# Windowed attention into two MLPs: an opening loaded in smaller pieces, its first scores in three banks, weight splits and one addition moved to later steps

**Profiler page.** The page is one execution under the profiler, slowest core; times in us unless marked ns, Lnnn a source line. Parts: engine busy times, 40 slices in busy tenths (PEclk is TensorE's granted clock), DMA queues, the critical chain, the costliest instruction groups (busy, mean ns, idle before and its releaser), DMA issues.

```text
span 629.8 us, 10144 instructions
## 1 busy us (share of the span) xinstructions
PE 621.8 (99%) x3892; PEld 579.0 (92%) x3892; DVE 388.0 (62%) x840; ACT 276.7 (44%) x635; POOL 88.9 (14%) x92
## 2 busy tenths in 40 slices
PE   8999999999999999999999999999999999999998
PEld 7789999999999999998998988988988988988987
DVE  5896674577646588887277277276276376376342
ACT  6986765566445455552342332332332432432410
POOL 2653333323333332000000000000000000000000
PEclk9999999999999999999999999999999999999999
DMA  8814130123100010022102103003003003000012
GB/s 330 348 68 193 69 135 1 35 100 138 64 2 0 1 35 34 1 68 101 35 0 101 34 1 104 31 1 110 25 1 122 12 2 131 4 0 1 1 51 100
DMA packets 10704, 40.78 MB, mean 65 GB/s; under 512 B 1312, under 2 KB 1568, under 8 KB 9376
## 3 DMA queue, kind: packets, MB, share of 16 engines
q1 hardware_dynamic: 10656, 40.13, 17.7%
HBM read 37.77 MB, written 2.36 MB: 64 GB/s over the span
## 4 chain that ended last, share of the span: by engine, by line
PE 94%; ACT 1%; DVE 1%; DMA 1%; issue 1%; SPq 0%; POOL 0%; DVEq 0%; ACTq 0%
PE banks L1123 31%; PE banks L1099 28%; PE banks L1068 16%; PE banks L1048 15%; PE banks L1035 1%; DMA unit_in<-in_units 1%; PE banks L1009 1%; PE banks L1022 1%; ACT prob L498 1%; PE banks L1115 0%; DVE sp_l L734 0%; DVE prob L684 0%; ACT hid_hi L539 0%; ACT probT L507 0%; ACT sp_l L534 0%
## 5 line engine op out<-in xcount | busy, mean ns | idle before, releaser
L1123 PE MATMUL banks<-wb_hi,ehid_hi 128*128 128x512 f32 x284 | 110.5, 389 | 0.0
L1123 PE MATMUL banks<-wb_lo,ehid_hi 128*128 128x512 f32 x284 | 110.5, 389 | 0.0
L1123 PE MATMUL banks<-wb_hi,ehid_lo 128*128 128x512 f32 x284 | 110.5, 389 | 0.0
L431 POOL TENSOR_TENSOR sp_c<-sp_e,sp_c 128x384 f32<-128x384 f32 x48 | 63.6, 1324 | 135.3 <-DVE sp_c L720 135.3
L862 DVE SCALAR_TENSOR_TENSOR part<-banks,gate,part 128x512 f32<-128x512 f32 x62 | 46.6, 751 | 54.0 <-PE banks L1123 54.0
L1099 PE MATMUL banks<-T_lo,aop_hi 128*128 128x288 f32 x256 | 75.6, 295 | 0.0
L1099 PE MATMUL banks<-T_hi,aop_lo 128*128 128x288 f32 x256 | 75.6, 295 | 0.0
L1099 PE MATMUL banks<-T_hi,aop_hi 128*128 128x288 f32 x256 | 75.3, 294 | 0.0
L1068 PE MATMUL banks<-hid_hi,wb_hi 128*128 128x384 f32 x192 | 65.8, 342 | 0.8 <-DVE wb_lo L672 0.7
L1048 PE MATMUL banks<-xy_hi,wa_hi 128*128 128x384 f32 x192 | 66.3, 345 | 0.0
L1068 PE MATMUL banks<-hid_hi,wb_lo 128*128 128x384 f32 x192 | 64.3, 335 | 0.0
(11 more groups left out here) (106 smaller groups left out, 1247.5 us busy)
## 6 DMA issues: line engine op xcount, KB each, us to landing
unit_in<-in_units SPq DMA_DIRECT2D x8, 1024.0 KB, 6.3
raw_a<-in_w SPq DMA_DIRECT2D x16, 512.0 KB, 3.3
raw_b<-in_w SPq DMA_DIRECT2D x16, 512.0 KB, 3.3
raw_a<-in_w_in SPq DMA_DIRECT2D x8, 512.0 KB, 6.0
raw_b<-in_w_out SPq DMA_DIRECT2D x8, 512.0 KB, 4.2
part<-in_units SPq DMA_DIRECT2D x2, 1024.0 KB, 12.1
out_dram<-part SPq DMA_DIRECT2D x8, 256.0 KB, 2.0
unit_in<-in_units SPq DMA_DIRECT2D x2, 384.0 KB, 7.7
```

The lines of the kernel that those rows point to most:

```text
L431: pool.tensor_tensor(sp_c[:, s, :], sp_e[:, s, :], sp_c[:, s, :], ALU.subtract).then_inc(lost_done, 1)
L1123: m = pe.matmul(TOKEN_BANKS[T], ehid[x][:, i, P * T:P * T + P], wb[a][:, f, :], start=(i == 0 and j == 0), stop=(i == 3 and j == 2))
```

**Timings so far.**

- time, median of 3 runs: 631.67 us (631.52 to 632.1)
- the profiled execution's own time: 631.56 us
- its span: 629.8 us
- TensorE busy: 621.8 us (99%)
- VectorE busy: 388.0 us (62%)
- ScalarE busy: 276.7 us (44%)
- GpSimd busy: 88.9 us (14%)
- granted TensorE clock: 9 (90% or more of full speed) in all 40 slices

**Computes.**

```python
def _attn_ref(q, k, v):            # (2, 8, 576, 64) each
    scores = scale * np.matmul(q, k.transpose(0, 1, 3, 2))
    mask = (rel >= 0) & (rel < 64)             # rel = query position - key position
    scores = np.where(mask, scores, -1000000000.0)
    scores = scores - np.max(scores, axis=-1, keepdims=True)
    attn = np.exp(scores)
    attn = attn / (np.sum(attn, axis=-1, keepdims=True) + 1e-09)
    return np.matmul(attn, v)
def _moe_ref(x, w_in, w_out):      # 1152 tokens, 512 -> 2048 -> 512
    h = x @ w_in
    g = np.maximum(h, 0.0) + np.log1p(np.exp(-np.abs(h)))
    return g @ w_out
def _moe2_ref(x, domain_probs, w1, w2):   # 4 experts, 512 -> 1024 -> 512
    p = domain_probs / (domain_probs.sum(-1, keepdims=True) + 1e-09)
    for e in range(4):
        h = np.maximum(x @ w1[e], 0.0)
        out += p[:, e:e + 1] * (h @ w2[e])
```

**Change tried.** Queries and keys of units 0 to 3 are loaded unit by unit, each with a semaphore of its own; group 2 is loaded in two pieces, and its values come behind group 3. The three score windows of unit 0 go into three banks, and each can be masked as soon as it is there. The high parts of weight blocks 0 to 4 are made after units 5 to 9 (before: 4, 5, 7, 8, 9), and GpSimd's low parts follow them; those of blocks 2 and 3 wait for unit 9's normalisation, and, at step 0, GpSimd's work on the second weights and block 4 waits for unit 10's. Block 5 is split in step 2, block 6 in step 5, block 7 in step 6 (before: 3, 4, 5). On VectorE the last addition of the softplus of steps 0 to 2 stands behind the next step's masking.

```diff
--- before.py
+++ after.py
@@ -32,7 +32,8 @@
 N_WARM = 8
 SLOTS = 3
 EARLY = 2
-SPLIT_GROUPS = 2
+SPLIT_GROUPS = 3
+SINGLE = 4
 Q_COLS = 2 * 3 * P
 K_COLS = 2 * (UNIT + WIN)
 UNIT_QK = 3 * P + UNIT + WIN
@@ -210,6 +211,10 @@
         def score_bank(u):
             return ps_score[u % 2 if u < ALT_SCORED else 0]
 
+        def score_block(u, w):
+            bank = (score_bank(0), ps[1], ps[2])[w] if u == 0 else score_bank(u)
+            return bank[:, P * w:P * w + P]
+
         def pT_bank(u):
             return ps[3] if u < ALT_UNITS and u % 2 else ps_pT
 
@@ -240,14 +245,15 @@
         raw_a_in = [sem(f"raw_a_in{j}") for j in range(2)]
         raw_b_in = [sem(f"raw_b_in{j}") for j in range(2)]
         unit_landed = [sem(f"unit_landed{i}") for i in range(SLOTS + EARLY)]
-        scores_landed = [sem(f"scores_landed{g}") for g in range(SPLIT_GROUPS)]
-        first_unit_landed = sem("first_unit_landed")
+        scores_landed = sem("scores_landed")
+        unit_scores_landed = [sem(f"unit_scores_landed{u}") for u in range(SINGLE)]
         gate_in = sem("gate_in")
         out_sent = sem("out_sent")
         warm_zero = sem("warm_zero")
         consts = sem("consts")
         score_done = sem("score_done")
         negmax_done = sem("negmax_done")
+        first_scores = sem("first_scores")
         first_maxima = sem("first_maxima")
         exp_done = sem("exp_done")
         eps_done = sem("eps_done")
@@ -291,9 +297,9 @@
 
 
 
-        FIRST_SPLIT = {4: 0, 5: 1, 7: 2, 8: 3, 9: 4}
+        FIRST_SPLIT = {5: 0, 6: 1, 7: 2, 8: 3, 9: 4}
         EPS_AHEAD = range(2, SCORED - 1)
-        LATE_SPLIT = {3: 5, 4: 6, 5: 7}
+        LATE_SPLIT = {2: 5, 5: 6, 6: 7}
 
         def f32(ap):
             return ap.bitcast(F32)
@@ -318,8 +324,12 @@
 
             QK = Q_COLS + K_COLS
 
+            def unit_queries_keys(u):
+                cols = slice(UNIT_QK * (u % 2), UNIT_QK * (u % 2) + UNIT_QK)
+                sp.dma_start(slots[u // 2][:, cols], units[u // 2][:, cols]).then_inc(unit_scores_landed[u], 16)
+
             def first_queries_keys(g):
-                sp.dma_start(slots[g][:, 0:QK], units[g][:, 0:QK]).then_inc(scores_landed[g], 16)
+                sp.dma_start(slots[g][:, 0:QK], units[g][:, 0:QK]).then_inc(scores_landed, 16)
 
             def first_values(g):
                 sp.dma_start(slots[g][:, QK:SLOT], units[g][:, QK:SLOT]).then_inc(unit_landed[g], 16)
@@ -345,13 +355,13 @@
             def down_in(b):
                 return lambda j: w_out[4 * b + j]
 
-            sp.dma_start(slots[0][:, 0:UNIT_QK], units[0][:, 0:UNIT_QK]).then_inc(first_unit_landed, 16)
-            sp.dma_start(slots[0][:, UNIT_QK:2 * UNIT_QK], units[0][:, UNIT_QK:2 * UNIT_QK]).then_inc(scores_landed[0], 16)
-            first_queries_keys(1)
+            for u in range(SINGLE):
+                unit_queries_keys(u)
             first_values(0)
-            attention_inputs(2)
+            first_queries_keys(2)
             first_values(1)
             attention_inputs(3)
+            first_values(2)
             up_weights(0, up_in(0), (0,))
             attention_inputs(4)
             up_weights(0, up_in(0), (1,))
@@ -447,25 +457,25 @@
                 pool.wait_ge(exp_done, u + 1)
                 pool.tensor_scalar(rowsum[:, u % 3, :], rowsum[:, u % 3, :], EPS, None, ALU.add).then_inc(eps_ahead, 1)
 
-            for u in (2, 3, 4):
+            for u in (2, 3, 4, 5):
                 add_eps(u)
-            for i, unit in enumerate((4, 5, 6, 7)):
-                add_eps(unit + 1)
-                if unit in FIRST_SPLIT:
+            for i, unit in enumerate((5, 6, 7, 8)):
+                if unit + 1 in EPS_AHEAD:
+                    add_eps(unit + 1)
+                if i < 2:
                     pool.wait_ge(wa_hi, FIRST_SPLIT[unit] + 1)
                 else:
                     pool.wait_ge(norm_done, unit + 1)
                 up_low_half(i // 2, i % 2)
-            for i, unit in zip(range(len(FIRST_SPLIT) - 1, 2 * len(FIRST_SPLIT) - 2), (8, 9, 9, 9)):
-                pool.wait_ge(norm_done, unit + 1)
-                if i == 4:
-                    pool.wait_ge(wa_hi, 3)
-                elif i == 6:
-                    pool.wait_ge(wa_hi, 4)
+            for i in range(4, 8):
+                pool.wait_ge(norm_done, SCORED)
+                if i % 2 == 0:
+                    pool.wait_ge(wa_hi, i // 2 + 1)
                 up_low_half(i // 2, i % 2)
             for k in range(STEPS):
                 lost(k // FT, k % FT)
                 if k == 0:
+                    pool.wait_ge(norm_done, SCORED + 1)
                     pool.wait_ge(wb_hi, 1)
                     down_low_half(0)
                     down_low_half(1)
@@ -674,14 +684,19 @@
 
             def masked_scores(u):
 
-                dve.wait_ge(score_done, u + 1)
+                if u > 0:
+                    dve.wait_ge(score_done, u + 1)
                 if u >= 3:
                     dve.wait_ge(pT_done, u - 2)
                 c, half, _ = unit_place(u)
                 first = (2 * c + half) % 3 == 0
                 for w in range(3):
                     m = 0 if first and w == 0 else 1
-                    e = dve.tensor_tensor_reduce(prob[:, u % 3, w, :], score_bank(u)[:, P * w:P * w + P],
+                    if u == 0 and w < 2:
+                        dve.wait_ge(first_scores, w + 1)
+                    elif u == 0:
+                        dve.wait_ge(score_done, 1)
+                    e = dve.tensor_tensor_reduce(prob[:, u % 3, w, :], score_block(u, w),
                                                  mask[:, m, :], -SCALE, BIG, ALU.add, ALU.min,
                                                  negmax[:, u % 3, w:w + 1])
                     if u == 0 and w < 2:
@@ -892,6 +907,8 @@
                 n, f = k // FT, k % FT
                 if k + SCORED < N_UNITS:
                     masked_scores(k + SCORED)
+                if 0 < k <= LAG:
+                    activation((k - 1) // FT, (k - 1) % FT)
                 if k < LAG:
                     rounded(n, f)
                     relu_ln(n, f)
@@ -909,7 +926,8 @@
                         row_inverse(k + SCORED)
                     if k + WEIGHED < N_UNITS:
                         x_low(k + WEIGHED)
-                activation(n, f)
+                if k >= LAG:
+                    activation(n, f)
                 if n >= 1 and f == LAG - 1:
                     for t in range(KT):
                         first_out(n - 1, t)
@@ -997,17 +1015,19 @@
         def _(pe):
             def scores(u):
                 s = slot_of(u // 2)
-                if u == 0:
-                    pe.wait_ge(first_unit_landed, 16)
+                if u < SINGLE:
+                    pe.wait_ge(unit_scores_landed[u], 16)
                 elif u < 2 * SPLIT_GROUPS:
-                    pe.wait_ge(scores_landed[u // 2], 16)
+                    pe.wait_ge(scores_landed, 16)
                 else:
                     pe.wait_ge(unit_landed[s], arrived(u // 2))
                 if u >= 2:
                     pe.wait_ge(negmax_done, last_of_score_bank(u))
                 for w in range(3):
-                    m = pe.matmul(score_bank(u)[:, P * w:P * w + P], q_slots[s][:, u % 2, w, :],
+                    m = pe.matmul(score_block(u, w), q_slots[s][:, u % 2, w, :],
                                   k_slots[s][:, u % 2, WIN * w:WIN * w + P], start=True, stop=True)
+                    if u == 0 and w < 2:
+                        m.then_inc(first_scores, 1)
                 m.then_inc(score_done, 1)
 
             def transpose_probs(u):
```

**Outcome.** Slower: a run takes 1.3% more time than it did.

The changed kernel took 639.71 us, median of 6 runs (638.09 to 642.93); the kernel before took 631.57 us beside it (631.37 to 632.1). The ratio is 1.0132, 95% interval 1.0104 to 1.016: about 8.1 us slower, where 2.4 us slower had been forecast. The profiled execution took 638.09 us, its span is 636.3 us, 6.5 us more than before. It is the fastest of the six, so the trace shows the smaller end of the loss.

What follows compares the result with a forecast made beforehand. From about 45.65 us TensorE never idles, so hold-ups add whole; before that VectorE and ScalarE set the pace. 631.67 - 1.5 (opening) + 3.9 (late splits) = 634.1 us, range 632.9 to 635.2.

Steps and rivals of the forecast that it cites:

- the sign: Whole kernel: the change was claimed to make it slower, chance 0.87; within 0.2% 0.07, faster 0.06.
- the main wait: Start of step 6: TensorE waits about 2.0 us for VectorE's split of block 6; repeated next step for block 7.
- a gain of 1.5 us in the opening: Before about 45.65 us: faster addition, earlier transposes and loads, one split fewer in step 3, together 1.5 us saved.
- a cost of 3.9 us for the late splits: Steps 6 and 7: TensorE waits for the splits of blocks 6 and 7, 3.9 us for both, nothing downstream absorbing them.
- The rival with the opening's gain kept whole: Both splits of blocks 6 and 7 ready before TensorE needs them, 630.0 us; chance of faster 0.06.
- an earlier start of the units: Opening: single loads bring units 2 and 4 earlier; no separate size given.
- a quicker addition: Unit 10: with GpSimd's five weight-splitting operations held back, the small addition takes a fraction of 0.74 us.
- earlier transposes at unit 10: Unit 10: TensorE's transposes, which waited 0.86 us for the small addition, start earlier.
- a shorter step 3: Step 3, whose last operation TensorE awaits for 0.71 us at 45.65 us, loses one weight split.
- the early splits' delay: First low halves of the weights come one or two units later, hold up first up-projections; no separate size.
- The head start: Units 2 and 4 come earlier through single loads, but much of it is lost to later low halves of weights.
- the moved additions: The addition awaiting GpSimd's difference (1.08 us) goes behind the next unit's masking, freeing masking, exponentials and a copy.

**Why the prediction had the sign and the main wait, and missed the time.**

The prediction was a sum of two terms, a gain of 1.5 us in the opening and a cost of 3.9 us for the late splits. Both were mis-sized: the opening lost about 2.6 us, which makes some 4.1 us of a miss of 5.7 us; and the late splits cost about 5.7 us, because a wait was counted at its own length and nothing was put down for the clock, which makes some 1.8 us. (These two make 5.9 us; the difference is within what the runs can tell.)

**The main cause.** The splits of weight blocks 6 and 7 were put one step later, so that each is made at the end of the very step behind which TensorE needs it. TensorE then waits 2.12 us before the up-projection of step 6 and 2.12 us before that of step 7. Put into the kernel before alone, this took 638.05 us beside 632.27 us, ratio 1.0091; taken out of the changed kernel, it left 634.88 us, ratio 1.0042. That is about 5.7 us for these two splits, with what follows from them, and about 2.6 us for the opening. The two ratios add up to 1.0133, and the whole change measured 1.0132; each is known only to about 1 us either way, so the closeness of the sum is in part luck.

**The waits, forecast at 3.9 us for both: right.** The prediction took the split that VectorE did in that place in the kernel before and set its end against the start of the projection. The chain in the changed kernel is the one that was named: TensorE's weighting of unit 13, ScalarE's high parts, VectorE's low half of x, its addition, its split (56.37 + 0.68 us), and the projection at 57.15 us. It measured 2 x 2.12 = 4.24 us. Of the 0.34 us more, 0.20 us is a hand-over that the forecast left out: in the changed kernel's trace 0.10 us lie between the split's end and TensorE's start, both times. The rest is arithmetic: 55.71 + 0.68 is 56.39 us and not 56.35, and twice the difference was rounded down. (The rival with the opening's gain kept whole had a slip too: 631.67 - 1.5 is 630.2 and not 630.0.)

**What the waits bring with them: left out of the sum.** The prediction counted a wait as its own length. In the profiled execution of the changed kernel the granted clock was 0.50 from 66 to 68 us and 0.67, as the mean of a stretch in which it rose again, from 68 to 70 us, behind the second wait: the lower of the two levels, 1.2 GHz where 2.4 had been granted before. Before it fell, TensorE had been idle for 2.12 us, busy for about 6 us and idle for 2.12 us again. The projection of step 7 took 3.60 us instead of 2.29 us, and 1.64 us of the 6.53 us by which this execution's span grew lie there. The Trainium skill ("TensorE: Matmul & The Clock Gate", "Part 1: The HAM clock gate") names the same two levels and says that the clock depends on how busy the engine has recently been; the trace agrees, 0.50 and 1.00, and it shows the fall behind gaps of about 2 us each. That the waits bring the fall is shown by the runs; why some executions are spared is not. With only the two late splits in the kernel before, the clock fell behind both waits in one execution, and the runs spread from 636.87 us (mean clock 1.000; 4.6 us over the median beside it, nearly the waits alone) to 638.76 us (0.995). With one late split three of four runs kept the clock and paid for the wait alone (633.78 to 634.48 us beside 632.27 us); the fourth did not (635.08 us, 0.997). The six runs of the changed kernel, 638.09 to 642.93 us at mean clocks of 0.997 down to 0.992, have this spread too.

**The opening, forecast at a gain of 1.5 us: wrong, it is a loss.** The prediction credited an earlier start of the units, a quicker addition and earlier transposes at unit 10, and a shorter step 3, and took the early splits' delay for a small deduction. With only the two late splits put back into the changed kernel the loss was about 2.6 us (1.0042, 1.0027 to 1.0057). This is the larger part of the miss. Its parts:

- The head start was real and was lost at one load. The exponentials of unit 7 began at 17.96 us instead of 18.96 us. But unit 8 needs group 4, which still comes behind the same bytes: issued at 5.81 us instead of 4.91 us, it landed at 18.58 us, and unit 8's scores started at 18.63 us, against 18.38 us before, with 1.10 us of TensorE's time spent waiting. Splitting the loads in front of it moved the waiting and brought the landing no earlier.
- The early splits one unit later cost by themselves: 633.29 us beside 631.59 us with nothing else changed, ratio 1.0025 (1.0016 to 1.0034). The low part of block 1 now comes behind unit 8's normalisation. Before, it stood behind unit 7's normalisation and, in GpSimd's order, behind the small addition of unit 8, so that it needed unit 8's exponentials and group 4's load as well, but not the normalisation: its second half began at 22.52 us then and at 23.84 us in the changed kernel. The load of blocks 4 and 5 waits for the buffer that this low part frees: it was issued at 24.77 us instead of 23.35 us in the changed kernel, and VectorE, whose program has the cast of block 4 next, stood 1.94 us before it, instead of 0.98 us. The prediction named this delay and then counted it as eating only a part of the gain. With the smaller loads the old place is not free either: there VectorE stood 0.93 us before the high part of block 0, whose load had not landed, and TensorE 1.24 us behind it.
- What is left (the smaller loads, the three banks, GpSimd's work held back in step 0, the moved additions, block 5 in step 2) is, in sum, worth nothing that can be measured: with every weight split but block 5's back in its old place, the kernel took 631.5 us, ratio 1.0006 (0.9991 to 1.0022). This and the 1.0025 of the early splits make 1.0031, where 1.0042 was measured for the opening; the intervals allow both, so it is not shown whether something is left over. There were gains: the wait of 0.86 us before unit 10's transposes vanished, and from step 0's softplus to step 2's projection the changed kernel took 4.33 us (27.53 to 31.86) where the kernel before took 5.21 us (26.50 to 31.71). They were given back in step 3, where TensorE waited 1.07 us for the low half of unit 11 and 0.49 us for a weight split.
- The prediction credited the moved additions with part of the gain, and later, from the trace, I blamed them for the wait in step 3. Neither held: with them, too, back in their own steps the kernel took 631.74 us, ratio 1.0005, and that wait was still 0.89 us. Block 5's split in step 2 and GpSimd's deferred work remain as candidates; they were not tried apart. In the changed kernel that split took 1.32 us on VectorE while GpSimd was normalising unit 12, but with the additions back it took 0.68 us and the wait was there all the same, so its length alone is not the cause.

The Trainium skill ("GPSIMD Engine Reference", "1. Specifications") says that GpSimd's SBUF interfaces are shared with VectorE, and that instructions with two SBUF inputs are among those that contend. The trace agrees: subtractions of two such inputs took 1.22 and 1.32 us beside GpSimd's work, 0.55 and 0.68 us without. The trace also shows it for an addition with one such input, 0.74 us beside GpSimd's four splitting operations of step 0 (the prediction counted five) and 0.17 us without. Holding GpSimd back freed that addition for unit 10, and slowed the same additions for the next two units to 0.66 and 0.45 us, where each had taken 0.17 us.

**The sum again, by the runs.** Forecast: -1.5 + 3.9 = 2.4 us. Measured: +2.6 us (opening, ratio 1.0042) and +5.7 us (late splits with their clock, ratio 1.0091), together 8.3 us, where the medians of the changed kernel and the kernel before lie 8.1 us apart. How much of the opening's 2.6 us is the clock stays open: with the two late splits put back, three of four runs had mean clock 0.997 and took 634.87 to 635.04 us, and the one with 1.000 took 633.42 us, but only that one has a trace. So some 1.5 us of the typical run may be the clock; with only the early splits moved, all ten runs kept it (0.999 or 1.000) and still lost 1.7 us.

**What to carry to other kernels.**

An operation at the end of an engine's in-order step, behind a value that the busiest engine makes last in the same step, must not feed the first thing that the busiest engine does in the next: give it one step of slack, and look for this whenever a table of such places is shifted. Where gaps of some 2 us are cut into an otherwise unbroken TensorE, count their length and a possible stretch at half clock behind them. And before a head start is priced, look for the load that caps it: cutting the loads in front of it into pieces moves the waiting and does not bring the load earlier.

**What the runs showed of the hardware that was not expected.**

The granted clock can fall to 0.50 behind single gaps of about 2.1 us, and does not always: in the profiled execution with two such gaps, 7.5 us of work apart (54.2 to 56.3 us, and 63.8 to 65.9 us), it fell behind both, in the changed kernel's only behind the second, and in the one with a single gap not at all. In the opening of the kernel whose early splits were back, it was 0.50 from 20 to 26 us in one execution, behind waits of 0.95 and 1.36 us, with TensorE busy for 3.03 us between 15 and 20 us; with the late splits alone put back, TensorE was busy for 2.95 us between 15 and 20 us, and the clock stayed at 1.00. The same code of the changed kernel thus spread over 638.09 to 642.93 us, while the kernel before stayed within 631.1 and 632.68 us over all its runs.

Group 4's load landed at very different times behind the same loads. With the smaller loads it was issued at 5.8 to 6.1 us, and TensorE began on it at 18.63, 18.72, 19.81 and 20.39 us in four executions. With the loads of the kernel before it was issued at 4.9 to 5.2 us; in three executions TensorE came to it between 18.2 and 18.5 us and did not wait, and in the one with only the early splits moved it waited until 19.28 us. So one trace of an opening that hangs on its last load shows one draw of several, and four executions of each kind do not show whether the smaller loads also bring it later.
